# Attention and two MLPs on one core: the first MLP in five chunks of 464 and 460 tokens instead of six of 384

## The chip, the core and the metric

The kernel runs on 1 core of a Trainium2 chip, in one launch. The metric is the device time of one execution in microseconds (us). Engines: PE is TensorE's matmuls, PEld its weight loads, DVE is VectorE, ACT is ScalarE, POOL is GpSimd, SP is SyncE, which here only issues transfers. TensorE's clock has two levels, 2.4 GHz (granted clock 1.00 in the profile) and 1.2 GHz (0.50).

## What is computed

```python
attn_out = _attn_ref(q, k, v, f)            # 4 x 8 heads, 576 positions, head size 64, causal, with decay
x = attn_out.transpose(0, 2, 1, 3).reshape(2304, 512)
h = x @ w_in                                 # 512 -> 2048
g = np.maximum(0.01 * h, h)
x = g @ w_out                                # 2048 -> 512
h = x @ w2_in                                # 512 -> 1024
solu = h * softmax(h)                        # row by row
ln = (solu - mean) / sqrt(var + 1e-6) * g_ln
out = ln @ w2_out                            # 1024 -> 512
```

Inputs and result are float32. Each product is made of three passes on rounded parts: with a = a_hi + a_lo, it is a_hi b_hi + a_hi b_lo + a_lo b_hi.

## The kernel before, in words

The program is written out by hand for each engine, with semaphores between them; the order of the code is the order of the work. It has three stages: attention (32 heads in 16 pairs), the first MLP, and the second MLP in 18 tiles of 128 tokens.

**First MLP.** The 2304 tokens lie as columns of `xT` and are cut into six chunks of `CH` = 384. In each chunk PE goes through `NF` = 16 slices of the hidden layer. `hidden(cn, p, n, first)` makes one slice of h with 12 matmuls (4 depths times 3 passes, L1051), 384 columns each. ACT then writes 0.01 h to `slope_h` (L605), DVE takes the maximum into `g32` (L835), rounds it to `gh` (L839) and puts the rest into `gl` (L841). `project(cn, n, first)` adds that slice to the output with 8 matmuls on `gh` (L1067) and 4 on `gl` (L1071). PE's order is hidden(n), then project(n-1), so the activation of a slice runs beside the matmuls of its neighbours. A slice therefore is 24 matmuls. Chunk 0 is written out, chunks 1 to 4 are a loop of two rounds with two chunks in each, chunk 5 is written out.

**Inputs of a chunk.** ACT's `chunk_hi` rounds columns of `xT` into `xh` and DVE's `chunk_lo` (L750) puts the rest into `xl`; there are two buffers, taken in turn. Chunk 0's inputs are made during the last pair of attention, each later chunk's during slices 4 to 7 of the chunk before.

**Weights of the first MLP.** SP loads pieces of `w_in` and `w_out` into two raw buffers each. POOL splits `w_in` (L471, L473). DVE splits `w_out` in `split_wout(n)`: a rounding (L825) and a subtraction (L827). In chunk 0 it does so one piece at a time, just ahead of `leaky(n)` of the same slice. A raw buffer has the next but one piece loaded into it: `load_wout(n)` (L371) on SP waits until piece n-2 is split.

**Second MLP.** `hidden2` makes a tile (L1103), DVE and ACT do softmax and normalisation, `turn2` transposes (L1115), `project2` makes the output (L1127, L1130). Its weights go over raw buffers too: ACT's `weights_hi` rounds pieces of `w2_out` (L665) and POOL subtracts (L499). `RAW2` = 6 raw pieces are loaded ahead: two in the freed first input buffer, the two `win_raw` and the two `wout_raw`. The other two follow into buffers that come free, and ACT rounds them after it has stored the last chunk's output (`store_act`, L616).

Of the kernel before, what the change touches and what calls it, by code (L numbers as in the profile page):

```python
# [36 lines left out]
def mlp_attention_kernel(nc, qkT, v, f, w_in, w_out, w2_in, w2_out, g_ln, ident_in, out):  # L37
# [11 lines left out]
    CH = 384  # L49
    CHUNKS = TOK // CH  # L50
# [4 lines left out]
    assert S % 64 == 0 and HALF <= 512 and TOK % CH == 0 and CH <= S and DM == 512 and LAST == 64  # L55
# [6 lines left out]
    with ctx:  # L62
# [35 lines left out]
        wout_raw = [place(f"wout_raw{p}", [P, 512], F32) for p in range(2)]  # L98
# [5 lines left out]
        slope_h = place("slope_h", [P, CH], F32)  # L104
# [38 lines left out]
        assert (CHUNKS - 1) % 2 == 1  # L143
# [160 lines left out]
        def _(sp):  # L304
# [86 lines left out]
            for n in range(NF2):  # L391
# [5 lines left out]
                if n == 2:  # L397
                    sp.wait_ge(w2in_lo, 2 * KD)
# [111 lines left out]
        def _(act):  # L510
# [38 lines left out]
            def chunk_hi(cn, p, k):  # L549

                nc.scalar.activation(xh[p][:, k, :], xT[:, k, bass.ds(cn * CH, CH)], ACT.Copy).then_inc(xs_hi, 1)
# [10 lines left out]
            def pair(hp, first, last):  # L562
                for k in range(STEPS):
# [18 lines left out]
                    if last and k >= STEPS - KD:  # L582
                        chunk_hi(0, 0, k - STEPS + KD)
# [28 lines left out]
            def store_act(cn):  # L612

                act.wait_ge(g_used, NF * cn + NF)
                for k in (range(KD) if isinstance(cn, int) and cn == CHUNKS - 1 else (0, 2)):
                    nc.scalar.activation(xT[:, k, bass.ds(cn * CH, CH)], bank[:, 4 + k, 0:CH], ACT.Copy  # L616
                                         ).then_inc(x2_act, 1)

            def chunk(cn, p, first, last):
                for n in range(NF):  # L620
                    slope(cn, n, first)
                    if n == 0 and not first:
                        store_act(cn - 1)
                    if 4 <= n < 4 + KD and not last:
                        chunk_hi(cn + 1, 1 - p, n - 4)
# [4 lines left out]
            with act.Fori(0, (CHUNKS - 2) // 2) as m:  # L630
                chunk(2 * m + 1, 1, False, False)
                chunk(2 * m + 2, 0, False, False)
            act.wait_ge(x2_dve, 2)
            chunk(CHUNKS - 1, 1, False, True)
# [56 lines left out]
        def _(dve):  # L691
# [56 lines left out]
            def chunk_lo(cn, p, k):  # L748
                dve.wait_ge(xs_hi, KD * cn + k + 1)
                nc.vector.tensor_tensor(xl[p][:, k, :], xT[:, k, bass.ds(cn * CH, CH)], f32(xh[p][:, k, :]),  # L750
# [26 lines left out]
            def pair(hp, first, last):  # L777
                for k in range(STEPS):
# [21 lines left out]
                    if last and k >= STEPS - KD:  # L800
                        chunk_lo(0, 0, k - STEPS + KD)
# [28 lines left out]
            def leaky(cn, n, first):  # L830
                s = NF * cn + n
                dve.wait_ge(h_slope, s + 1)
                if not (first and n == 0):
                    dve.wait_ge(g_lo, s)
                nc.vector.tensor_tensor(g32[:], bank[:, hidden_bank(n), 0:CH], slope_h[:], ALU.max).then_inc(h_act, 1)  # L835
                dve.wait_ge(h_act, s + 1)
                if not (first and n < 2):
                    dve.wait_ge(g_used, s - 1)
                nc.vector.tensor_copy(gh[n % 2][:], g32[:]).then_inc(g_hi, 1)  # L839
                dve.wait_ge(g_hi, s + 1)  # L840
                nc.vector.tensor_tensor(gl[n % 2][:], g32[:], f32(gh[n % 2][:]), ALU.subtract).then_inc(g_lo, 1)  # L841

            def store_dve(cn):

                dve.wait_ge(g_used, NF * cn + NF)
                for k in (1, 3):
                    nc.vector.tensor_copy(xT[:, k, bass.ds(cn * CH, CH)], bank[:, 4 + k, 0:CH]).then_inc(x2_dve, 1)

            def chunk(cn, p, first, last):
                for n in range(NF):  # L850
                    if first:
                        split_wout(n)
                    leaky(cn, n, first)
                    if n == 0 and not first:
# [321 lines left out]
```

## Time and profile before

| | us |
|---|---|
| runs | 874.10, 876.64, 877.09 |
| median | 876.64 |
| span of the profiled execution | 874.0 |
| own time of the profiled execution | not listed apart from the runs; the fastest of them is 0.1 above its span |
| PE busy, share of the span | 844.0, 97% |
| DVE, ACT, POOL busy | 536.7, 384.4, 258.1 |
| first matmul of the first MLP, first of the second MLP | 250.67, 651.44 |

A matmul's duration in the trace (334 ns for 384 columns) contains its passage through the array, in which the next one already runs. The pace is read from the starts of successive matmuls, or from the chain of waits, which lists how long a row of them was on it.

### The profile page before, as it was taken

Reading aid. Unit: us, or ns where it says so; the run is one execution under the profiler, and the core shown is the slowest. Engines: PE = TensorE matmul, PEld = TensorE weight load, DVE = VectorE, ACT = ScalarE, POOL = GpSimd, SP = SyncE. Lnnn points to the kernel's source line nnn. Section 1 sums busy time; section 2 is a strip of 40 time slices with the busy share of each in tenths; the row PEclk is TensorE's granted clock in tenths of the full one; section 3 lists DMA queues with packets and bytes.
Section 4 is the critical chain, followed back from the end, with each engine's and each line's share of the span. In section 5 each row is a group of like instructions: output and inputs, shape, how many; then the busy total and the mean of one; then the engine's idle time right before and its main releaser. Section 6 shows DMA issues by size and latency. Waiting matters only on the chain.

```text
span 874.0 us, 15873 instructions
## 1 busy us (share of the span) xinstructions
PE 844.0 (97%) x4928; PEld 766.6 (88%) x4928; DVE 536.7 (61%) x1224; ACT 384.4 (44%) x886; POOL 258.1 (30%) x272
## 2 busy tenths in 40 slices
PE   3999999999989999999999999999999999999997
PEld 2888878888889999999989999999997888888885
DVE  5788889898888654334334333433457766666663
ACT  3888888888831111112111111111126655555553
POOL 5678787777675300000000000000643110111100
PEclk9899999999999999999999999999999999999999
DMA  7666556556434310000000000000230000000000
GB/s 155 151 144 148 140 150 143 142 142 151 108 99 143 86 36 1 1 1 1 1 3 1 1 1 1 1 1 1 90 104 1 24 25 24 24 16 20 24 25 36
DMA packets 45255, 51.62 MB, mean 59 GB/s; under 512 B 22112, under 2 KB 30432, under 8 KB 45216
## 3 DMA queue, kind: packets, MB, share of 16 engines
q1 hardware_dynamic: 45216, 51.08, 22.1%
q8 instruction: 27, 0.44, 0.2%
q14 instruction: 12, 0.10, 0.0%
HBM read 46.28 MB, written 4.79 MB: 58 GB/s over the span
## 4 chain that ended last, share of the span: by engine, by line
PE 89%; ACT 4%; DVE 3%; issue 2%; POOL 0%; DMA 0%; ACTq 0%; DVEq 0%; POOLq 0%
PE bank L1051 23%; PE bank L1067 15%; PE bank L1103 11%; PE bank L1071 8%; PE bank L1127 8%; PE bank L997 7%; PE bank L964 5%; PE bank L1130 4%; PE bank L947 3%; PE bank L951 3%; PE bank L1115 2%; ACT sc L529 1%; ACT pth L538 1%; PE bank L975 1%; DVE ptl L735 1%
## 5 line engine op out<-in xcount | busy, mean ns | idle before, releaser
L605 ACT ACTIVATE slope_h<-bank 128x384 f32<-128x384 f32 x96 | 47.3, 492 | 329.5 <-PE bank L1051 329.5
L835 DVE TENSOR_TENSOR g<-bank,slope_h 128x384 f32<-128x384 f32 x96 | 53.5, 558 | 205.8 <-ACT slope_h L605 205.8
L1051 PE MATMUL bank<-xl,winh 128*128 128x384 f32 x384 | 128.6, 335 | 1.4 <-issue 1.4
L1051 PE MATMUL bank<-xh,winh 128*128 128x384 f32 x384 | 128.8, 335 | 0.7 <-issue 0.7
L1051 PE MATMUL bank<-xh,winl 128*128 128x384 f32 x384 | 128.5, 335 | 0.0
L1067 PE MATMUL bank<-gh,wouth 128*128 128x384 f32 x384 | 128.4, 334 | 0.0
L1067 PE MATMUL bank<-gh,woutl 128*128 128x384 f32 x384 | 128.3, 334 | 0.0
L529 ACT ACTIVATE sc<-sc,negmax 128x128 f32<-128x128 f32 (+4 forms) x160 | 95.7, 598 | 28.7 <-DVE negmax L729 28.5
L471 POOL TENSOR_SCALAR w2inh<-win_raw 128x512 fp32r<-128x512 f32 x8 | 5.5, 684 | 324.2 <-PE bank L1051 321.8
L729 DVE CUSTOM_DVE_ANT_0 sc<-bank,dec 128x128 f32<-128x128 f32 (+4 forms) x160 | 85.6, 536 | 17.4 <-PE bank L964 8.9
L735 DVE TENSOR_TENSOR ptl<-bank,pth 128x128 fp32r<-128x128 f32 (+4 forms) x160 | 76.5, 478 | 10.2 <-ACT pth L538 9.3
L1071 PE MATMUL bank<-gl,wouth 128*128 128x384 f32 x384 | 82.0, 334 | 0.0
L964 PE MATMUL bank<-ident,sc 128*128 128x128 f32 (+1 forms) x480 | 76.4, 268 | 5.5 <-DVE ptl L735 3.0
L947 PE MATMUL bank<-k_hh,q_hl 128*128 128x128 f32 (+2 forms) x192 | 68.7, 358 | 12.1 <-DVE q_hl L711 10.9
L997 PE MATMUL bank<-pth,v_hl 128*128 128x288 f32 (+4 forms) x256 | 77.5, 316 | 2.6 <-DVE o_pair L745 0.5
L1051 PEld LDWEIGHTS bank<-xl,winh 128*128 128x128 f32 x384 | 72.2, 188 | 1.7 <-issue 1.7
L1051 PEld LDWEIGHTS bank<-xh,winh 128*128 128x128 f32 x384 | 72.4, 188 | 1.0 <-issue 1.0
L1067 PEld LDWEIGHTS bank<-gh,wouth 128*128 128x128 f32 x384 | 72.1, 188 | 0.2 <-DVE gh L839 0.2
L1051 PEld LDWEIGHTS bank<-xh,winl 128*128 128x128 f32 x384 | 72.3, 188 | 0.0
L1067 PEld LDWEIGHTS bank<-gh,woutl 128*128 128x128 f32 x384 | 72.1, 188 | 0.0
L538 ACT ACTIVATE pth<-bank 128x128 fp32r<-128x128 f32 (+4 forms) x160 | 68.6, 429 | 7.7 <-PE bank L964 6.4
L951 PE MATMUL bank<-k_ll,q_hl 128*128 128x128 f32 (+2 forms) x192 | 71.4, 386 | 0.0
(104 smaller groups left out, 1790.4 us busy)
## 6 DMA issues: line engine op xcount, KB each, us to landing
qk_raw<-in_qkT SPq DMA_DIRECT2D x64, 288.0 KB, 4.2
dec<-cum_scratch SPq DMA_DIRECT2D x31, 288.0 KB, 3.3
win_raw<-in_w_in SPq DMA_DIRECT2D x24, 256.0 KB, 3.0
wout_raw<-in_w_out SPq DMA_DIRECT2D x18, 256.0 KB, 2.7
out_x<-o_t SPq DMA_DIRECT2D x18, 256.0 KB, 2.0
v_raw<-in_v SPq DMA_DIRECT2D x32, 128.0 KB, 3.0
w2out_raw<-in_w_out SPq DMA_DIRECT2D x4, 256.0 KB, 2.7
v_raw<-in_v SPq DMA_DIRECT2D x32, 16.0 KB, 2.6
```

What stands on the lines that cost most here:

```text
L529: nc.scalar.activation(sc[i][:, 0:w], sc[i][:, 0:w], ACT.Exp, bias=negmax[:, k:k + 1], scale=-1.0, accum_out=sums[hh][:, i:i + 1]).then_in ...
L538: nc.scalar.activation(pt_view(pth[hh], i), turned_view(k, i), ACT.Copy).then_inc(pt_hi, 1)
L729: nc.vector.tensor_tensor_reduce(sc[i][:, 0:w], src, dec[hh][:, 0:w], -(D ** -0.5), 3e38, ALU.add, ALU.min, negmax[:, k:k + 1]).then_inc(s ...
L735: nc.vector.tensor_tensor(pt_view(ptl[hh], i), turned_view(k, i), f32(pt_view(pth[hh], i)), ALU.subtract).then_inc(pt_lo, 1)
L947: mm(o, lhs, k_hh[hh][:, c0:c1], start=True, stop=False)
L951: last = mm(o, lhs, k_ll[hh][:, c0:c1], start=False, stop=True)
L964: last = nc.tensor.transpose(bank[:, 4 + k % 2, rows * j:rows * j + rows], sc[i][0:rows, P * j:P * j + P], ident[0:rows, 0:rows])
L997: last = mm(bank[:, 6 + half, a0 - q0:HALF], v_hl[hh][:, j, :], t[hh][:, j, a0:q1], start=(j == 0 and t is pth), stop=(j == last_key and t ...
L1051: last = mm(o, w[:, n, k, :], x[:, k, :], start=(m == 0), stop=(m == len(passes) - 1))
L1067: mm(bank[:, 4 + k, 0:CH], w[:, n, P * k:P * k + P], gh[n % 2][:], start=(n == 0 and w is wouth), stop=False)
L1071: last = mm(bank[:, 4 + k, 0:CH], wouth[:, n, P * k:P * k + P], gl[n % 2][:], start=False, stop=(n == NF - 1))
L1103: last = mm(bank[:, tile_banks(p).start + half, :], x[:, k, :], w[:, k, cols], start=(k == 0 and w is w2inh and x is x2h[p]), stop=(k == K ...
```

## The change

`CHUNKS` is 5: chunk 0 has 464 columns, the others 460. Everything that had 384 columns in the first MLP takes `chunk_width(cn)`. The loops over chunks on ACT, DVE and PE are gone; all five chunks are written out. To find room, ACT writes 0.01 h straight to `g32`, where DVE then takes the maximum in place, so that ACT now waits for `gl` of the slice before. The two `wout_raw` buffers move into the `xl` of the input buffer that chunk 1 will use; chunk 0 uses the other one (`xs_parity`). Because chunk 1's `xl` may only be written when all pieces of `w_out` are split, DVE splits two pieces before slice 0, then piece n+2 ahead of slice n, and makes chunk 1's four `xl` pieces ahead of slices 14 and 15. The second MLP has five raw pieces ahead instead of six: three in the freed input buffer and the two `win_raw`.

```diff
-    CH = 384
-    CHUNKS = TOK // CH
+    CHUNKS = 5
+    CH_REST = 460
+    CH = TOK - (CHUNKS - 1) * CH_REST
...
+    def xs_parity(cn):
+
+        return (cn + 1) % 2
+
+    def chunk_width(cn):
+
+        return CH if cn == 0 else CH_REST
...
-        wout_raw = [place(f"wout_raw{p}", [P, 512], F32) for p in range(2)]
+
+        raw_at = [xs_end - KD * CH * 4]
+        wout_raw = [place(f"wout_raw{p}", [P, 512], F32, raw_at) for p in range(2)]
...
-        slope_h = place("slope_h", [P, CH], F32)
...
-        w2out_raw = [place(f"w2out_raw{p}", [P, 512], F32, xs_at) for p in range(2)] + win_raw + wout_raw
+        w2out_raw = [place(f"w2out_raw{p}", [P, 512], F32, xs_at) for p in range(3)] + win_raw
...
-                if n == 2:
+                if n == RAW2 - 2:
                     sp.wait_ge(w2in_lo, 2 * KD)
...
-            def slope(cn, n, first):
-                s = NF * cn + n
+            def slope(cn, n):
+                s, w = NF * cn + n, chunk_width(cn)
                 act.wait_ge(h_ready, s + 1)
-                if not (first and n == 0):
-                    act.wait_ge(h_act, s)
-                nc.scalar.activation(slope_h[:], bank[:, hidden_bank(n), 0:CH], ACT.Copy, scale=SLOPE).then_inc(h_slope, 1)
+                if s > 0:
+                    act.wait_ge(g_lo, s)
+                nc.scalar.activation(g32[:, 0:w], bank[:, hidden_bank(n), 0:w], ACT.Copy, scale=SLOPE).then_inc(h_slope, 1)
...
-            def chunk(cn, p, first, last):
+            def chunk(cn):
                 for n in range(NF):
-                    if first:
-                        split_wout(n)
-                    leaky(cn, n, first)
-                    if n == 0 and not first:
+                    if cn == 0 and n + 2 < NF:
+                        split_wout(n + 2)
+                    if cn == 0 and n >= NF - 2:
+                        for k in range(2 * (n - NF + 2), 2 * (n - NF + 2) + 2):
+                            chunk_lo(1, xs_parity(1), k)
+                    leaky(cn, n)
+                    if n == 0 and cn > 0:
                         store_dve(cn - 1)
...
             dve.wait_ge(x_done, PAIRS)
-            chunk(0, 0, True, False)
-            with dve.Fori(0, (CHUNKS - 2) // 2) as m:
-                chunk(2 * m + 1, 1, False, False)
-                chunk(2 * m + 2, 0, False, False)
-            chunk(CHUNKS - 1, 1, False, True)
+            for n in range(2):
+                split_wout(n)
+            for cn in range(CHUNKS):
+                chunk(cn)
...
-            def chunk(cn, p, first):
+            for cn in range(CHUNKS):
                 for n in range(NF):
-                    hidden(cn, p, n, first)
+                    hidden(cn, n)
                     if n > 0:
-                        project(cn, n - 1, first)
-                    elif not first:
-                        project(cn - 1, NF - 1, False)
-
-            chunk(0, 0, True)
-            pe.wait_ge(wout_lo, NF)
-            with pe.Fori(0, (CHUNKS - 2) // 2) as m:
-                chunk(2 * m + 1, 1, False)
-                chunk(2 * m + 2, 0, False)
-            chunk(CHUNKS - 1, 1, False)
+                        project(cn, n - 1)
+                    elif cn > 0:
+                        project(cn - 1, NF - 1)
+                if cn == 0:
+                    pe.wait_ge(wout_lo, NF)
```

DVE at the start of the first MLP, before. `xT<-bank,o_pair` is the end of attention, `wouth` and `woutl` are the two halves of a split, `g`, `gh` and `gl` are the activation of a slice:

```order
L770 TENSOR_TENSOR xT<-bank,o_pair 128x576 [waits o_done,rinv_row]
L825 CAST wouth<-wout_raw_61 128x512 [waits wout_dma0,x_done]
L827 TENSOR_TENSOR woutl<-wout_raw_61,wouth 128x512 [waits wout_hi]
L835 TENSOR_TENSOR g_70<-bank,slope_h 128x384 [waits h_slope]
L839 CAST gh_65<-g_70 128x384 [waits h_act]
L841 TENSOR_TENSOR gl_67<-g_70,gh_65 128x384 [waits g_hi]
L825 CAST wouth<-wout_raw_62 128x512 [waits wout_dma1]
```

The same place of the changed kernel (its lines are numbered anew):

```order
L784 TENSOR_TENSOR xT<-bank,o_pair 128x576 [waits o_done,rinv_row]
L839 CAST wouth<-wout_raw_61 128x512 [waits wout_dma0,x_done]
L841 TENSOR_TENSOR woutl<-wout_raw_61,wouth 128x512 [waits wout_hi]
L839 CAST wouth<-wout_raw_62 128x512 [waits wout_dma1]
L841 TENSOR_TENSOR woutl<-wout_raw_62,wouth 128x512 [waits wout_hi]
L839 CAST wouth<-wout_raw_61 128x512 [waits wout_dma0]
L841 TENSOR_TENSOR woutl<-wout_raw_61,wouth 128x512 [waits wout_hi]
L847 TENSOR_TENSOR g_69<-bank,g_69 128x464 [waits h_slope]
L851 CAST gh_65<-g_69 128x464 [waits h_act]
L853 TENSOR_TENSOR gl_67<-g_69,gh_65 128x464 [waits g_hi]
```

Two more splits stand between the end of attention and the first activation, and the third split reads buffer 61 for the second time.

ACT where the first MLP ends and the second begins, before. `w2outh` is a piece of rounded output weights, `e_t` the softmax's exponential, `xT<-bank` the store of the last chunk, `x2h` the rounded input of a later tile:

```order
L665 ACTIVATE w2outh<-wout_raw_62 128x512 [waits w2out_dma5]
L639 ACTIVATE e_t_119,st_131<-bank,st_131 128x1024 [waits mx_done]
L616 ACTIVATE xT<-bank 128x384 [waits g_used]
L616 ACTIVATE xT<-bank 128x384 x3
L665 ACTIVATE w2outh<-w2out_raw_116 128x512 [waits w2out_dma0]
L665 ACTIVATE w2outh<-w2out_raw_117 128x512 [waits w2out_dma1]
L645 ACT_TABLE_LOAD
L645 ACTIVATE st_131<-st_131 128x1 [waits st_step]
L647 ACT_TABLE_LOAD
L647 ACTIVATE st_131<-st_131 128x1 [waits ln_var]
L610 ACTIVATE x2h_112<-xT 128x512 [waits h2_ready]
```

The same place of the changed kernel:

```order
L678 ACTIVATE w2outh<-win_raw_60 128x512 [waits w2out_dma4]
L652 ACTIVATE e_t_119,st_131<-bank,st_131 128x1024 [waits mx_done]
L633 ACTIVATE xT<-bank 128x460 [waits g_used]
L633 ACTIVATE xT<-bank 128x460 x3
L678 ACTIVATE w2outh<-w2out_raw_115 128x512 [waits w2out_dma0]
L678 ACTIVATE w2outh<-w2out_raw_116 128x512 [waits w2out_dma1]
L678 ACTIVATE w2outh<-w2out_raw_117 128x512 [waits w2out_dma2]
L658 ACT_TABLE_LOAD
L658 ACTIVATE st_131<-st_131 128x1 [waits st_step]
L660 ACT_TABLE_LOAD
L660 ACTIVATE st_131<-st_131 128x1 [waits ln_var]
L627 ACTIVATE x2h_111<-xT 128x512 [waits h2_ready]
```

One rounding of a weight piece moved from ahead of the softmax to behind the store.

## Rows read from the trace of the kernel before

**Rows 1.** Busy time by engine in the steady first MLP; then TensorE's clock, DMA share, GB/s:
```profile
456.00:651.00 195.00, 195.00 (x1127) 195.00 (x1126) 80.40 (x155) 31.07 (x66) 19.18 (x19) 1.00 0.06 20
```
**Rows 2.** The chain of waits: start us, us, what; first MLP, then second:
```profile
257.90 2.08 PE bank L1051 x12
...
445.11 2.08 PE bank L1051 x12
...
679.22 5.45 PE bank L1103 x24
684.67 3.63 PE bank L1127 x16
688.30 1.82 PE bank L1130 x8
```
**Rows 3.** The same chain where the loop over chunks 1 to 4 turns back:
```profile
449.27 0.73 issue
...
451.67 1.35 issue
...
456.08 2.08 PE bank L1051 x12
```
**Rows 4.** Timeline at the first MLP's start: start us, us, engine, line, [idle before]:
```profile
253.15 0.98 DVE L827 TENSOR_TENSOR woutl<-wout_raw,wouth 128x512 fp32r<-128x512 f32 x1
...
254.16 0.34 SPq L371 DMA_DIRECT2D wout_raw<-in_w_out  x1
...
254.21 0.56 DVE L835 TENSOR_TENSOR g<-bank,slope_h 128x384 f32<-128x384 f32 x1
...
254.80 0.70 DVE L839 CAST gh<-g 128x384 fp32r<-128x384 f32 x1
...
255.55 0.19 PEld L1067 LDWEIGHTS bank<-gh,wouth 128*128 128x128 f32 x1 [0.19 <-DVE gh L839]
```
**Rows 5.** Tile wout_raw, ns min/median/max, with transfers to landing, from 248 us on:
```profile
L825 DVE CAST wouth<-wout_raw x16: 414/420/1507, 252.7 to 311.9; 128x512 fp32r<-128x512 f32 x16
L827 DVE TENSOR_TENSOR woutl<-wout_raw,wouth x16: 691/693/984, 253.1 to 312.4; 128x512 fp32r<-128x512 f32 x16
...
DMA to landing us min/median/max: 2.4/2.6/3.1
```
**Rows 6.** The same tile's transfers in the whole run:
```profile
DMA to landing us min/median/max: 2.4/2.7/6.0
```
**Rows 7.** PE's idle time early in attention, in the timeline:
```profile
22.59 0.63 PE L964 MATMUL bank<-ident,sc 128*128 128x128 f32 x4 [2.32 <-DVE ptl L735]
```
**Rows 8.** PE by stretches: us, busy, then granted clock, DMA share, GB/s:
```profile
23.50:29.50 6.00, 6.00 (x29) 0.50 0.81 194
248.50:251.50 3.00, 3.00 (x13) 0.50 0.48 138
252.00:254.00 2.00, 2.00 (x13) 1.00 0.01 3
449.00:453.00 4.00, 1.94 (x10) 1.00 0.02 4
```
**Rows 9.** Timeline between the two MLPs:
```profile
659.55 1.63 ACT L616 ACTIVATE xT<-bank 128x384 f32<-128x384 f32 x4
...
661.03 1.18 ACT L665 ACTIVATE w2outh<-w2out_raw 128x512 fp32r<-128x512 f32 x2
...
661.77 2.54 POOL L499 TENSOR_TENSOR w2outl<-w2out_raw,w2outh 128x512 fp32r<-128x512 f32 x2 [3.15 <-ACT w2outh L665]
...
665.45 1.09 PE L1115 MATMUL bank<-ident,y_t 128*128 128x128 f32 x8 [0.78 <-DVE y_t L892]
...
667.16 0.50 PE L1103 MATMUL bank<-w2inh,x2h 128*128 128x512 f32 x1 [0.62 <-POOL x2l L492]
```
**Rows 10.** DVE and POOL side by side at the end of the first MLP:
```profile
650.64 2.67 POOL L499 TENSOR_TENSOR w2outl<-w2out_raw,w2outh 128x512 fp32r<-128x512 f32 x2 [12.43 <-ACT w2outh L665]
...
650.67 1.49 DVE L839 CAST gh<-g 128x384 fp32r<-128x384 f32 x1
```
**Rows 11.** PE's last weighting of attention, in the timeline:
```profile
248.42 0.55 PE L997 MATMUL bank<-pth,v_hl 128*128 128x288 f32 x1 [0.54 <-DVE o_pair L745]
```

More of the change, by code:

```diff
@@ L54, in mlp_attention_kernel, with chunk_columns @@
     AHEAD = 4
-    assert S % 64 == 0 and HALF <= 512 and TOK % CH == 0 and CH <= S and DM == 512 and LAST == 64
+    assert S % 64 == 0 and HALF <= 512 and CH_REST <= CH <= 512 and CH <= S and DM == 512 and LAST == 64
+    def xs_parity(cn):
+        return (cn + 1) % 2
+    def chunk_width(cn):
+        return CH if cn == 0 else CH_REST
+    def chunk_columns(cn):
+        start = 0 if cn == 0 else CH + (cn - 1) * CH_REST
+        return slice(start, start + chunk_width(cn))
     cum_dram = nc.dram_tensor("cum_scratch", [HEADS, S], F32, kind="Internal").ap()
@@ L549, in chunk_hi @@
             def chunk_hi(cn, p, k):
-                nc.scalar.activation(xh[p][:, k, :], xT[:, k, bass.ds(cn * CH, CH)], ACT.Copy).then_inc(xs_hi, 1)
+                nc.scalar.activation(xh[p][:, k, 0:chunk_width(cn)], xT[:, k, chunk_columns(cn)], ACT.Copy
+                                     ).then_inc(xs_hi, 1)
             def spread_rinv(hp, hh):
@@ L614, in store_act @@
                 act.wait_ge(g_used, NF * cn + NF)
-                for k in (range(KD) if isinstance(cn, int) and cn == CHUNKS - 1 else (0, 2)):
-                    nc.scalar.activation(xT[:, k, bass.ds(cn * CH, CH)], bank[:, 4 + k, 0:CH], ACT.Copy
+                for k in (range(KD) if cn == CHUNKS - 1 else (0, 2)):
+                    nc.scalar.activation(xT[:, k, chunk_columns(cn)], bank[:, 4 + k, 0:chunk_width(cn)], ACT.Copy
                                          ).then_inc(x2_act, 1)
-            def chunk(cn, p, first, last):
+            for cn in range(CHUNKS):
+                last = cn == CHUNKS - 1
                 for n in range(NF):
-                    slope(cn, n, first)
-                    if n == 0 and not first:
+                    slope(cn, n)
+                    if n == 0 and cn > 0:
                         store_act(cn - 1)
                     if 4 <= n < 4 + KD and not last:
-                        chunk_hi(cn + 1, 1 - p, n - 4)
+                        chunk_hi(cn + 1, xs_parity(cn + 1), n - 4)
+                    if last and n == 7:
+                        act.wait_ge(x2_dve, 2)
                     if last and 8 <= n < 10:
                         tile_hi(n - 8, n - 8)
-            chunk(0, 0, True, False)
-            with act.Fori(0, (CHUNKS - 2) // 2) as m:
-                chunk(2 * m + 1, 1, False, False)
-                chunk(2 * m + 2, 0, False, False)
-            act.wait_ge(x2_dve, 2)
-            chunk(CHUNKS - 1, 1, False, True)
             def softmax(t, p):
@@ L1035, in _, with hidden @@
                     weigh(PAIRS - 1, 1, half, j)
-            def hidden(cn, p, n, first):
-                s = NF * cn + n
+            def hidden(cn, n):
+                s, w, p, first = NF * cn + n, chunk_width(cn), xs_parity(cn), cn == 0
                 if first:
@@ L1047, in hidden, with project @@
                     pe.wait_ge(x_done, PAIRS)
-                o = bank[:, hidden_bank(n), 0:CH]
-                passes = [(w, x, k) for k in range(KD) for w, x in ((winh, xh[p]), (winl, xh[p]), (winh, xl[p]))]
-                for m, (w, x, k) in enumerate(passes):
-                    last = mm(o, w[:, n, k, :], x[:, k, :], start=(m == 0), stop=(m == len(passes) - 1))
+                o = bank[:, hidden_bank(n), 0:w]
+                passes = [(wt, x, k) for k in range(KD) for wt, x in ((winh, xh[p]), (winl, xh[p]), (winh, xl[p]))]
+                for m, (wt, x, k) in enumerate(passes):
+                    last = mm(o, wt[:, n, k, :], x[:, k, 0:w], start=(m == 0), stop=(m == len(passes) - 1))
                 last.then_inc(h_ready, 1)
-            def project(cn, n, first):
-                s = NF * cn + n
+            def project(cn, n):
+                s, c, first = NF * cn + n, chunk_width(cn), cn == 0
                 pe.wait_ge(g_hi, s + 1)
@@ L1070, in project @@
                 for k in range(KD):
[L1071 removed]
+                    last = mm(bank[:, 4 + k, 0:c], wouth[:, n, P * k:P * k + P], gl[n % 2][:, 0:c],
                               start=False, stop=(n == NF - 1))
                 last.then_inc(g_used, 1)
[L1075 removed]
+            for cn in range(CHUNKS):
                 for n in range(NF):
[L1077 removed]
+                    hidden(cn, n)
                     if n > 0:
[L1079 to L1088 removed]
+                        project(cn, n - 1)
[3 more added lines that the diff above has]
+                    pe.wait_ge(wout_lo, NF)
             def hidden2(t, p):
```

44 lines of the change are left out of this document (20 added, 24 removed).

## The prediction

> **What bounds the kernel now.** I read the busy times by stage first. In the steady first MLP PE has no idle time at all, at the full clock, while DVE is busy 80 of 195 us [rows 1]. So in this stage only PE's pace, and the holes at its edges, make time. The chain of waits gives the pace. From the hidden slice at 257.90 to that at 445.11 lie 45 slices: 187.21/45 = 4.160 us, and 4.160/24 = 173.3 ns a matmul of 384 columns. In the second MLP 48 matmuls of 512 columns take 5.45 + 3.63 + 1.82 = 10.90 us, or 227.1 ns each [rows 2]. A column at 2.4 GHz is 0.417 ns, so 384 columns are 160.0 ns and 512 are 213.3: what is left, 13.3 and 13.8 ns, hardly depends on the width. Third, I looked for holes. There is one where the loop over the chunks turns back: PE stands in "issue", waiting for no engine [rows 3]. Fourth, the timeline at the stage's two edges, because the change reorders DVE at the one and ACT at the other.
>
> **The change, part by part.** The sum is made against the profiled execution, with a span of 874.0 us.
>
> *Fewer matmuls on the same columns.* Six chunks are 6 x 16 x 24 = 2304 matmuls, five are 1920; the columns stay. On the straight line between 384 and 512 columns [rows 2], a matmul of 464 takes 173.3 + 80 x 0.420 = 206.9 ns and one of 460 takes 205.3. The last slice's 12 projections follow the second MLP's first matmuls and only fill PE's hole of 0.78 us before the transposes [rows 9]: they cost 12 x 32 ns = 0.38 us more there and nothing at the end. So I count 2292 x 173.3 = 397.2 against 384 x 206.9 + 1524 x 205.3 = 392.3: **-4.9 us**. With a fixed 13.3 ns at every width it would be -5.5.
>
> *The loop.* From 445.11 to 456.08 are 10.97 us for two slices of 4.16 [rows 2, 3]: 2.65 us are lost, once, since the loop has two rounds. Straight code before and after it shows no such hole [rows 1]. **-2.65**; the other end is 0, if longer straight code stalls as well. The loops of ACT and DVE are beside PE and cost nothing either way.
>
> *The start of the first MLP.* Here the change adds a wait. PE makes hidden slices 0 and 1, then needs `gh` of slice 0; before, it waited 0.19 us for it, so DVE was just in time, with one split ahead of the activation [rows 4]. Now three splits stand there, and the third needs its raw buffer loaded anew. SP issues that load only when the first split is over, at 254.16; it lands 2.6 us later (2.4 to 3.1) [rows 4, 5]. The second split fits in between. From 256.8: rounding 0.42 and subtraction 0.69 [rows 5], the maximum 0.56 and the rounding to `gh` 0.70 [rows 4], each of the last two some 0.08 longer for 80 more columns, and about 0.1 between instructions: `gh` at 259.4, and 259.6 if one of them is held up beside POOL. PE's two slices grow by 24 x 33.6 ns = 0.8 us and end near 256.3. The hole is 259.6 - 256.3 = **+3.3 us**; ends 2.6 (earliest landing, nothing held up) and 3.9 (latest, held up). Later slices have no hole: each gives DVE 24 x 0.207 = 5.0 us for one split and one activation, some 2.9 us together, and their pieces are loaded by then. Behind the held DVE only PE waits; ACT's new wait for `gl` has half a slice of room.
>
> *The clock.* PE fell to 1.2 GHz early in attention, after 2.32 us of idle time [rows 7], and stayed there for over 6 us; it fell again at the end of attention and was back by 252 [rows 8]. It did not fall where 4.0 us held 1.94 us of matmuls [rows 8]. A hole of 3.3 us is longer than the first, and whole. I expect a fall, of the shorter kind: some 3.3 us at half speed, in which half the work is left undone, **+1.6**. Ends: 0 and 1.7 in this case.
>
> *The passage to the second MLP.* ACT stores the last chunk, rounds two weight pieces, and its chain ends in POOL's `x2l`, on which PE waits at 667.16 [rows 9]. The store's four copies are 76 columns wider: at most 1.63/4/384 = 1.06 ns a column, 0.3 us together. One more piece is rounded there, 1.18/2 = 0.59. That is +0.9. POOL must also subtract a third piece, 2.54/2 = 1.27 us [rows 9], ahead of `x2l`. Its three pieces, from about 662.1, would end near 665.9, and `x2l`, taken as 1.27 long too, would start at 667.16 - 1.27 + 0.9 = 666.8: by that order alone the third piece hides. But DVE and POOL get in each other's way: a rounding on DVE took 1.49 us instead of 0.7 or less when POOL's subtraction had started just before it [rows 4, 10]. I take **+1.0**, ends 0.9 and 1.4. The Trainium skill, "SBUF — State Buffer", section "Who interferes with whom", says that the port pair which DVE and GpSimd share is an exclusive lock that the first comer holds for its whole instruction; the trace agrees as far as the 1.49 us go. By that rule DVE's normalisation of tile 0 would slip between two of POOL's pieces, `x2l` would come half a microsecond later still, and the sum would be 0.4 us higher.
>
> *The end of attention.* DVE's four `xl` pieces are 80 columns wider, and DVE is what PE waits for at 248.42 [rows 11]. A column costs between (0.693 - 0.56)/128 = 1.04 ns and 0.56/384 = 1.46 ns [rows 4, 5]: 4 x 80 of them are **+0.3** (to 0.5).
>
> *Together:* -4.9 - 2.65 + 3.3 + 1.6 + 1.0 + 0.3 = -1.35 us on 874.0. The three runs' median of 876.64 is 2.6 above that span, for reasons that one trace does not show; I put the difference on the median: 876.64 - 1.35 = **875.3 us**.
>
> **The rivals.**
>
> *The clock holds.* The hole is there, but the clock stays up, as it did at 449 to 453 us [rows 8]. For it: PE is dense on both sides of the hole. Against: the fall after 2.32 us [rows 7]. -1.35 - 1.6 = -2.95: 873.7. With every cheap end (-5.5, 2.6, 0.9, 0.3) it is -4.4: 872.3.
>
> *The first slice is not held up.* If the third piece's load or the splits cost PE next to nothing, both hole and fall go: -4.9 - 2.65 + 1.0 + 0.3 = -6.25: 870.4. For it: little but that loads sometimes land at 2.4. Against: in the listed order the load can't start before the first split is over.
>
> *Slower: the third piece lands late.* A transfer into this buffer once took 6.0 us [rows 6]. Then the hole is 6.7 us, and the clock may stay low for 6 us as it did from 23.5 on [rows 8], +3.0: -4.9 - 2.65 + 6.7 + 3.0 + 1.0 + 0.3 = +3.5: 880.1. It decides from a landing 1.35 us later than counted, near 4 us. Against: from 248 us on none took over 3.1 [rows 5].
>
> *The hole of the loop stays.* If straight code of five chunks must also be fetched in pieces that come late, 2.65 us come back: 877.9. Against: chunk 0 and the last chunk are straight code without holes.
>
> *No fixed part.* If a matmul's 13 ns grew with its columns, the pace would be 173.3/384 = 0.451 ns a column and the first term 0: 880.2. The 512-column rows speak against it, they would take 231 ns. The Trainium skill, "TensorE: Matmul & The Clock Gate", section "Back-to-back issue gap", gives a fixed part of only 2.5 ns at the full clock, which speaks against this change: 384 matmuls fewer would be worth 1.0 us, and the time 879.2. The trace disagrees with 13.3 and 13.8 ns.
>
> **How the numbers follow.** Forecast 0.46 (its own range 873.8 to 876.5), clock holds 0.25, not held up 0.13, late landing 0.08, loop 0.05, no fixed part 0.03. A measurement of this kernel can tell about 0.5%, 4.4 us, from no change. Faster by more, under 872.3: the third case, half of the next one's cheap end, and a little for the spread of the runs: 0.24. Slower by more, over 881.0: the late landing with the higher ends elsewhere, 0.07. Within: 0.69. The range runs from 870.4 to 878.3, which takes in the third case's centre and the loop's and leaves out most of the late landing and the last rival.
>
> **What would show it.** Hidden slices should follow each other every 4.93 us (24 x 205.3 ns) without the hole in "issue". PE should idle about 3.3 us before its first `gh` matmul, and the wait must end on DVE, whose third split waits for a transfer; the granted clock should be 0.50 for some 3 us behind it. Between the MLPs the wait for `x2l` should be about 1 us later after the last hidden slice. The prediction is wrong if the first activation comes before 257.5, if a slice takes less than 4.88 or more than 4.98 us, or if the clock stays up.

## The result: slower by 1.0%, and the profile after

| | before | after |
|---|---|---|
| median of 4 runs each | 876.16 us | 885.76 us |
| ratio, 95% interval | | 1.0104 [1.0082, 1.0126] |
| profiled execution: span | 874.0 us | 885.1 us |
| first hidden matmul | 250.67 | 252.33 (+1.66) |
| from there to the second MLP's first matmul | 400.76 | 407.63 (+6.9) |
| from there to tile 2's first matmul | 15.73 | 16.68 (+0.95) |
| from there to tile 3's first matmul | 11.82 | 13.42 (+1.6) |
| from there to the end | 195.0 | 195.0 |

The forecast was 875.3 us, with a range to 878.3. The profiled execution after took 886.89 us, the longest of its four runs. A run's time stands 1.8 us above the span of its profile (886.89 over 885.1 here).

**The steady pace.** First the chain of waits of the changed kernel in chunk 0 (464 columns), then in the chunks of 460; start, us and what, as in [rows 2]:

```profile
272.66 2.52 PE bank L1067 x12
...
328.28 2.54 PE bank L1067 x12
...
343.43 2.52 PE bank L1067 x12
...
418.83 2.52 PE bank L1067 x12
```

Eleven slices lie between the first two starts: 55.62/11 = 5.056 us, 210.7 ns a matmul. Fifteen lie between the last two: 75.40/15 = 5.027 us, 209.4 ns. The forecast had 206.9 and 205.3. Less 0.417 ns a column, 17.3 and 17.8 ns are left over, where [rows 2] gave 13.3 and 13.8. So the matmul term is 384 x 210.6 + 1524 x 209.5 - 397.2 = +2.9 us (with the means over all slices) where -4.9 was counted: off by 7.8 us. Neither holes nor the clock explain it: PE's busy time by stretches (us, busy and count, granted clock, DMA share, GB/s) answers to [rows 1, 8]:

```profile
262.70:267.00 4.30, 4.30 (x11) 0.50 0.32 79
267.50:650.00 382.50, 382.50 (x1826) 1.00 0.08 23
676.90:680.30 3.40, 3.40 (x9) 0.50 0.00 0
```

From 267.5 to 650 PE is busy without a gap at the full clock. The hole of the loop [rows 3] is gone. The other two rows show the two places where the clock was at its lower level.

**The start of the first MLP.** The chain after, and behind it the two waits of PE (in total, times, longest) that grew:

```profile
254.34 0.85 DVE wouth L839
...
255.22 1.67 DVE woutl L841
...
256.90 2.48 DMA wout_raw<-in_w_out
...
261.14 1.51 DVE gh L851
...
262.69 3.46 PE bank L1083 x8
266.15 1.44 PE bank L1087 x4
...
270.13 1.68 PE bank L1083 x8
271.82 0.84 PE bank L1087 x4
```
```profile
PE bank L1083 <- DVE gh L851: 4.4, 1, 4.4
...
PE bank L1114 <- POOL x2l L508: 2.2, 1, 2.2
```

This is the forecast mechanism: the third split waits for a load that could not start before the first split was over. Before, PE waited 0.19 us [rows 4]; now 4.4. The first split took 0.85 + 1.67 us where [rows 4, 5] have 0.42 and 0.98, and the rounding to `gh` 1.51 where they have 0.70. Behind the hole, eight projections took 3.46 us and four 1.44, against 1.68 and 0.84 a slice later: 2.4 us lost at clock 0.50. Together: 2.9 - 2.65 + 4.2 + 2.4 = 6.9, the whole growth of the first MLP.

**The end of attention.** The same three matmuls near the end of attention, before and after, in the timeline (start us, us, what):

```profile
241.16 0.52 PE L964 MATMUL bank<-ident,sc 128*128 128x128 f32 x3
```
```profile
242.44 0.52 PE L980 MATMUL bank<-ident,sc 128*128 128x128 f32 x3
```

Of the +1.66 of the first hidden matmul, 1.28 was there already, in code that the change leaves alone. From these matmuls to the first hidden one it is 9.51 us before and 9.89 after, 0.38 more.

**The passage.** The chain between the MLPs after, beside [rows 9]:

```profile
668.14 1.89 ACT xT L633 x4
...
675.32 1.27 POOL x2l L508
...
676.63 7.35 PE bank L1114 x24
```

In the chain before, the same 24 matmuls of tile 2:

```profile
667.16 5.74 PE bank L1103 x24
```

What `x2l` needs, `x2h` from ACT (before, then after) and POOL's free hands (the late pieces after, ns min/median/max):

```profile
665.15 0.61 ACT L610 ACTIVATE x2h<-xT 128x512 fp32r<-128x512 f32 x1
```
```profile
674.51 0.61 ACT L627 ACTIVATE x2h<-xT 128x512 fp32r<-128x512 f32 x1
```
```profile
L515 POOL TENSOR_TENSOR w2outl<-w2out_raw,w2outh x3: 1258/1297/2277, 670.6 to 674.1; 128x512 fp32r<-128x512 f32 x3
```

The third tile comes 0.95 us later after the first one. Counted from the first tile's first matmul, `x2h` ends after 14.32 us before and after 15.16 now: 0.84 of the 0.95 are ACT's, with its wider stores and one more rounding. `x2l` began 0.08 us behind it before and 0.20 after: POOL's late pieces add the other 0.12. One of the three took 2.28 us instead of 1.3, beside DVE's normalisation of tile 0 (`y_t`, 1.36 us from 671.63). Not foreseen was what follows: the 24 matmuls of tile 2 take 7.35 us instead of 5.74, at clock 0.50 from 676.9 to 680.3. That is the 1.6 us from tile 2 to tile 3.

### The profile page after: what moved, and what is told of

Read it like the earlier page. It is cut to its first block, busy times and chain, and to the rows that moved or that the text cites. A ratio compares the mean times of both kernels' runs of the same rounds, so it can differ in the third digit from the quotient of the medians.

```text
span 885.1 us, 14610 instructions
## 1 busy us (share of the span) xinstructions
PE 851.5 (96%) x4544; PEld 731.4 (83%) x4544; DVE 525.5 (59%) x1170; ACT 380.7 (43%) x864; POOL 257.0 (29%) x272
## 4 chain that ended last, share of the span: by engine, by line
PE 91%; DVE 3%; ACT 2%; issue 1%; DMA 1%; POOL 1%; DVEq 0%; ACTq 0%
PE bank L1067 22%; PE bank L1083 15%; PE bank L1114 11%; PE bank L1013 8%; PE bank L1087 8%; PE bank L1138 7%; PE bank L980 6%; PE bank L963 4%; PE bank L967 4%; PE bank L1141 4%; PE bank L1126 2%; PE bank L991 1%; PE bank L966 1%; DMA dec<-cum_scratch 1%; POOL w2outl L515 0%
## 5 line engine op out<-in xcount | busy, mean ns | idle before, releaser
L622 ACT ACTIVATE g<-bank 128x460 f32<-128x460 f32 (+1 forms) x80 | 44.4, 555 | 340.3 <-PE bank L1067 332.8
L847 DVE TENSOR_TENSOR g<-bank,g 128x460 f32<-128x460 f32 (+1 forms) x80 | 51.0, 638 | 223.7 <-ACT g L622 223.7
L1083 PE MATMUL bank<-gh,wouth 128*128 128x460 f32 (+1 forms) x320 | 120.2, 376 | 4.4 <-DVE gh L851 4.4
L1083 PE MATMUL bank<-gh,woutl 128*128 128x460 f32 (+1 forms) x320 | 119.6, 374 | 0.0
L1067 PE MATMUL bank<-xh,winl 128*128 128x460 f32 (+1 forms) x320 | 119.5, 373 | 0.0
L1067 PE MATMUL bank<-xl,winh 128*128 128x460 f32 (+1 forms) x320 | 119.0, 372 | 0.0
L1067 PE MATMUL bank<-xh,winh 128*128 128x460 f32 (+1 forms) x320 | 118.8, 371 | 0.0
L742 DVE CUSTOM_DVE_ANT_0 sc<-bank,dec 128x128 f32<-128x128 f32 (+4 forms) x160 | 85.6, 536 | 17.3 <-PE bank L980 8.9
L1087 PE MATMUL bank<-gl,wouth 128*128 128x460 f32 (+1 forms) x320 | 80.5, 373 | 0.0
L1083 PEld LDWEIGHTS bank<-gh,wouth 128*128 128x128 f32 x320 | 60.6, 189 | 12.5 <-DVE gh L851 4.8
L1013 PE MATMUL bank<-ptl,v_hl 128*128 128x288 f32 (+4 forms) x256 | 66.9, 290 | 0.0
L1087 PEld LDWEIGHTS bank<-gl,wouth 128*128 128x128 f32 x320 | 60.6, 189 | 7.2
```

Of the source, the lines that this page charges most:

```text
L742: nc.vector.tensor_tensor_reduce(sc[i][:, 0:w], src, dec[hh][:, 0:w], -(D ** -0.5), 3e38, ALU.add, ALU.min, negmax[:, k:k + 1]).then_inc(s ...
L1013: last = mm(bank[:, 6 + half, a0 - q0:HALF], v_hl[hh][:, j, :], t[hh][:, j, a0:q1], start=(j == 0 and t is pth), stop=(j == last_key and t ...
L1067: last = mm(o, wt[:, n, k, :], x[:, k, 0:w], start=(m == 0), stop=(m == len(passes) - 1))
L1083: mm(bank[:, 4 + k, 0:c], w[:, n, P * k:P * k + P], gh[n % 2][:, 0:c], start=(n == 0 and w is wouth), stop=False)
L1087: last = mm(bank[:, 4 + k, 0:c], wouth[:, n, P * k:P * k + P], gl[n % 2][:, 0:c], start=False, stop=(n == NF - 1))
```

## Experiments

The theory after the result has four parts: a matmul's part beyond its columns is larger at 460 and 464 than at 384 and 512 (W, the width); the order of the splits makes the hole and the clock's fall; the late weight pieces hold up the third tile; the loop's hole is real and gone. The rivals are that the wide chunks pay for their place in memory, not for their width, or that the long straight code or another stage slows PE.

**The pace by itself.** `ruler` is the kernel before, with rows of 48 matmuls of one width each behind its last output; they read weights that are there, and their results go nowhere. It and `ruler_2` below ran once each.

```diff
+            ruler = [(w, 512, 0) for w in (384, 512, 400, 416, 432, 448, 456, 460, 464, 468, 472, 480, 488, 496, 504, 508)]
...
+            for r, (w, stride, at) in enumerate(ruler):
+                for m in range(48):
+                    x0 = stride * (m % 4) + at
+                    mm(bank[:, (m // 12) % 4, 0:w], weight[:, P * (m % 24):P * (m % 24) + P], moving[:, x0:x0 + w],
+                       start=(m % 12 == 0), stop=(m % 12 == 11))
```

> The kernel before, with 25 rows of 48 matmuls added behind its last one, at full clock and with a weight load each: widths 384, 512, 400, 416, 432, 448, 456, 460, 464, 468, 472, 480, 488, 496, 504, 508 from aligned starts, then 460, 464, 480 at starts as far apart as they are wide, 384 with starts 464 apart, 384, 384 and 464 and 512 with starts shifted by 16, 4, 16 and 16 columns, and 384 again. Theory W (the width itself sets the fixed part of a matmul): 384 takes 173.3 ns, 512 takes 227, and 460 and 464 take 209.5 and 210.6 from aligned starts too, that is 3 to 5 ns above the straight line (205.3 and 206.9); 480 and 448 tell whether only some widths are dear. Theory L (the place of the rows in memory sets it): 460 and 464 take 205.3 and 206.9 from aligned starts, and more only where the starts are 460 or 464 apart, where 384 with starts 464 apart becomes dearer as well. Theory C (neither; the order of the code in the changed kernel): all widths lie on the line.

PE by stretches; each begins at the first start of a width and ends at that of the next, so that its length over 48 is the pace (the count in brackets also has neighbours that reach in). In this order 384, 512, 460 and 464 columns:

```profile
868.84:877.19 8.35, 8.35 (x50) 1.00 0.09 33
877.19:888.11 10.92, 10.92 (x50) 1.00 0.00 0
...
934.94:944.96 10.02, 10.02 (x49) 1.00 0.00 0
944.96:954.99 10.03, 10.03 (x50) 1.00 0.01 2
```

That is 173.9, 227.5, 208.8 and 208.9 ns. The straight line from 384 to 512 gives 205.7 at 460 and 207.4 at 464: both lie above it, by 3.1 and 1.5 ns, away from the kernel, its buffers and its waits. In the kernel they lie 4.2 and 3.7 ns above it. Most widths of this run and of `ruler_2`, ns a matmul and what is left after 0.417 ns a column:

```
columns   256   264   304   352   376   384   400   416   432   448   456   460   464   472   480   488   496   504   512
pace    119.7 120.1 137.8 159.9 173.2 173.9 180.1 188.3 195.5 202.9 208.6 208.8 208.9 213.2 216.9 225.7 223.3 227.0 227.5
left     13.0  10.1  11.1  13.3  16.5  13.9  13.5  14.9  15.5  16.2  18.6  17.1  15.6  16.6  16.9  22.3  16.7  17.0  14.2
```

What is left is 10 to 15 ns up to 400 columns (but 16.5 at 376) and 14.2 at 512; between them it is 15 to 22. `ruler_2` asks whether a common start, one weight tile or one bank cures it, and looks under 384:

```diff
-            ruler = [(w, 512, 0) for w in (384, 512, 400, 416, 432, 448, 456, 460, 464, 468, 472, 480, 488, 496, 504, 508)]
+            ruler = [(w, 512, 24, 4) for w in (384, 256, 264, 272, 288, 304, 320, 336, 352, 368, 376, 380, 388, 392, 512, 460)]
+            ruler += [(464, 0, 24, 4), (460, 512, 1, 4), (464, 512, 24, 1), (384, 512, 24, 1), (460, 464, 24, 1), (512, 512, 24, 1),
+                      (448, 512, 24, 4), (384, 512, 24, 4)]
```

> The kernel before with 24 more rows of 48 matmuls behind its last one: widths 384, 256, 264, 272, 288, 304, 320, 336, 352, 368, 376, 380, 388, 392, 512 and 460 from aligned starts; 464 with all reads at one start; 460 with one weight tile loaded every time; 464, 384, 460 (starts 464 apart) and 512 with all results in one bank; 448 and 384 again. If widths that are multiples of 128 are the cheap ones, 256 has a fixed part of 13 to 14 ns as 384 and 512 have, and the widths between have 15 to 19. If the fixed part rises with the width and only 512 is an exception, all widths up to 392 have 13 to 14. If reads or weight loads meet in memory, one start or one weight tile brings 464 and 460 back to 206.9 and 205.3 ns; otherwise they stay at 209 to 210.

464 columns from one start took 210.0 ns, into one bank 210.0; 460 with one weight tile 206.8. That leaves 15 to 17 ns: none comes down to the 13 to 14 of 384. The same plain row of 460 took 208.8 in the one run and 206.9 in the other, so a single figure is good to some 2 ns; at 460 the rows show 1.1 to 3.1 of the kernel's 4.2 ns. Why the part grows between 400 and 512 stays open.

**Width against layout.** `six_in_after` is the changed kernel cut into six chunks of 384 again, in rows that still lie 464 columns apart.

```diff
-    CHUNKS = 5
-    CH_REST = 460
-    CH = TOK - (CHUNKS - 1) * CH_REST
+    CHUNKS = 6
+    CH_REST = 384
+    CH = 464
```

> The changed kernel with six chunks of 384 columns instead of five; buffers stay 464 columns wide, everything else as changed. Theory W: slices follow each other every 4.16 us again, as before (24 x 173.3 ns), and the first MLP loses its 2.9 us: against the changed kernel about -2.5 us, since two of its hidden slices at the start are also shorter and the hole there grows by 0.8. About 882.5 to 883.5 where the changed kernel has 885.8. Theories L and C: slices stay above 4.16 us by the 3 to 5 ns a matmul that the wider ones have, 4.25 us, and the time rises to about 891.

Median 882.74 us, ratio to before 1.0059 [1.0044, 1.0075]. Five slices of its chain:

```profile
343.64 2.10 PE bank L1068 x12
345.74 1.41 PE bank L1084 x8
...
349.95 1.39 PE bank L1084 x8
...
364.64 2.10 PE bank L1068 x12
```

21.00/5 = 4.200 us; over all slices the mean is 174.9 ns a matmul, 1.6 more than in the kernel before. The ruler points the same way: 384 columns with starts 464 apart took 175.0, against 173.4 to 173.9 in its plain rows. So the total went down as theory W has it, but not by the slices: 2304 x 174.9 = 403.0 us against 384 x 210.6 + 1536 x 209.5 = 402.7 in the changed kernel. In this layout five wide chunks and six narrow ones cost the same, and that the total met the forecast of theory W is chance. The first MLP takes 407.6 us in both profiles: the hole is 3.1 us instead of 4.4 and some 0.5 us less is lost behind it, but the low clock at the end of attention lasts 3.9 us into the stage instead of 1.4, and the matmuls take 0.7 us more. The shorter span comes from ahead of the first MLP (1.7 us) and from the passage.

The distance of the rows can't be all of it. Each row of eight projections reads one row of one buffer, `gh[0]` or `gh[1]` in turn, and in steady running they alternate between 1.39 and 1.41 us: 173.4 ns a matmul from one buffer, the pace before, and 176.6 from the other (means over the stage). In the kernel before, all of them took 1.39. In the changed kernel they alternate too, 1.67 and 1.69 us:

```profile
345.95 1.67 PE bank L1083 x8
...
350.98 1.69 PE bank L1083 x8
```

There it is 209.1 and 211.1 ns, so that even the better buffer stays 3.8 ns above the line. The loss of 7.8 us is thus of two kinds, which the runs part only at 384 columns: the place of the operands in memory (1.6 ns x 2304 = 3.7 us there) and a width with a larger remainder.

**The order of the splits.** `splits_in_step` is the changed kernel with one split ahead of each of the first activations, as before; `splits_ahead` is the kernel before with the changed order alone.

```diff
-            for n in range(2):
-                split_wout(n)
...
-                    if cn == 0 and n + 2 < NF:
-                        split_wout(n + 2)
+                    if cn == 0:
+                        for piece in SPLITS[n]:
+                            split_wout(piece)
```

> The changed kernel, but DVE splits one piece of the output weights ahead of each of the slices 0 to 3, two ahead of slices 4 and 5, then one ahead of each up to 13. If the hole at the start of the first MLP (4.45 us before the first projection) comes from the three splits and the load between them, it shrinks to under 0.5 us, TensorE's clock doesn't fall there, and the time goes from 885.8 to about 879 (-4.2 for the hole and -2.2 for the stretch at half clock behind it). If the hole has another cause (the first slice's own inputs, the new wait of ACT), it stays.

> The kernel before with the splits of the output weights moved as in the change (two pieces before slice 0, then piece n+2 ahead of slice n), six chunks of 384, loops and buffers as before. If the hole at the start comes from this order alone, the first projection waits 3.3 to 5 us for DVE, TensorE's clock falls behind it in most executions, and the time rises by 4.5 to 7 us over the kernel before (877): 881.5 to 884. If it comes from the longer rows or from ACT's wait, the time stays at 877.

`splits_in_step`: 878.94 us, ratio 1.0020 [1.0011, 1.0030], 6.8 us under the changed kernel's median, 7.4 by the two ratios. Its chain runs from the 24 hidden matmuls straight into the projection, and no low clock follows (the 24 take 7.01 us because the low clock of the end of attention lasted to 255.4; DVE was early all the same, it waited 1.9 us for the first slice of h):

```profile
251.36 7.01 PE bank L1068 x24
258.38 1.67 PE bank L1084 x8
```

`splits_ahead`: 880.8 us, ratio 1.0058 [1.0036, 1.0079]. The new order alone costs the kernel before 4.9 us:

```profile
253.60 2.79 DMA wout_raw<-in_w_out
...
258.07 0.37 DVE gh L839
...
258.48 2.93 PE bank L1069 x8
261.41 0.99 PE bank L1073 x4
264.51 1.39 PE bank L1069 x8
265.89 0.69 PE bank L1073 x4
```

PE waits 3.2 us and then loses 2.93 + 0.99 - 1.39 - 0.69 = 1.8 us at the low clock. So the hole follows the order of the splits from both sides.

**The loop.** `loops_out` is the kernel before with its loops over the chunks written out on PE, ACT and DVE, and nothing else.

```diff
-            with pe.Fori(0, (CHUNKS - 2) // 2) as m:
-                chunk(2 * m + 1, 1, False)
-                chunk(2 * m + 2, 0, False)
+            for cn in range(1, CHUNKS - 1):
+                chunk(cn, cn % 2, False)
```

> The kernel before with its loops over chunks written out and nothing else. If the 2.65 us at the turn of the loop are fetching of the loop's first instructions, they go and nothing else changes: 873.5 where before has 876.2. If long straight code stalls as well, the holes are spread elsewhere and the time stays at 876.

873.56 us, ratio 0.9962 [0.9948, 0.9976]: 3.6 us less than before, and the slices run through where the loop turned:

```profile
447.12 2.08 PE bank L1049 x12
...
455.44 2.08 PE bank L1049 x12
```

Two slices in 8.32 us. The term of -2.65 us was right, and it was the one gain in the change. The Trainium skill, "Runtime: NRT & Kernel Launch", section "Instruction fetch mechanics", says that a taken branch to code that is no longer at hand makes the engine wait for its fetch; the hole of [rows 3] and its absence here agree.

**One raw buffer fewer.** `raw_five` is the kernel before with five raw pieces of `w2_out` instead of six.

```diff
-        w2out_raw = [place(f"w2out_raw{p}", [P, 512], F32, xs_at) for p in range(2)] + win_raw + wout_raw
+        w2out_raw = [place(f"w2out_raw{p}", [P, 512], F32, xs_at) for p in range(2)] + win_raw + wout_raw[:1]
```

> The kernel before with five raw pieces of the second MLP's output weights ahead instead of six, so that ACT rounds three pieces behind the store instead of two. If one more piece there is what makes the passage longer, the distance from the first matmul of the second MLP's tile 0 to that of tile 2 grows from 15.7 us to 16.3 to 16.8; if the passage is set elsewhere it stays at 15.7. The time is 877 to 878.5 then, too little to tell from its spread.

One run, 875.77 us. From the first tile to the third 16.37 us instead of 15.73, so the third late piece costs 0.64 by itself. `x2h` ends 14.84 us behind the first tile's first matmul, 0.52 later than before, so most of it is ACT's third rounding. The last stores took 1.52 us here and 1.89 in the changed kernel, which is the rest of the 0.95. POOL's last piece took 2.27 us, where those of [rows 9] took 1.27.

```profile
L499 POOL TENSOR_TENSOR w2outl<-win_raw,w2outh x1: 2267/2267/2267, 663.6 to 663.6; 128x512 fp32r<-128x512 f32 x1
```
```profile
664.97 0.61 ACT L610 ACTIVATE x2h<-xT 128x512 fp32r<-128x512 f32 x1
```

**Other widths.** `widths_mixed` is `splits_in_step` with chunks of 512, 384, 512, 384 and 512: widths that had been measured, with rows 512 and 384 columns apart. To find room it has four raw pieces of `w2_out`.

```diff
-    CH_REST = 460
-    CH = TOK - (CHUNKS - 1) * CH_REST
+    WIDTHS = (512, 384, 512, 384, 512)
+    ROWS = (384, 512)
```

> The changed kernel with the splits in step, but chunks of 512, 384, 512, 384 and 512 columns instead of 464 and four of 460: still five chunks and 1920 matmuls, and rows of the buffers as wide as their chunk. The first input buffer is smaller, so two raw pieces of the second MLP lie there instead of three (RAW2 is 4). If 460 and 464 are dear by their width, the slices take 5.45 us (24 x 227.1 ns) and 4.16 us, the matmuls 1152 x 227.1 + 768 x 173.3 = 394.7 us instead of 384 x 210.6 + 1536 x 209.5 = 402.7: -8.0, and +0.6 to +1.0 for the piece that ACT rounds later. From 878.9 to about 871.5, which is below the kernel before and below the one with only its loops written out (873.6). If the number of chunks or the new order costs the time and not the width, it stays at 879.

872.12 us, ratio 0.9964 [0.9937, 0.9991]. Slices of 512 and of 384:

```profile
303.51 2.72 PE bank L1069 x12
...
308.95 2.72 PE bank L1069 x12
...
381.37 2.08 PE bank L1069 x12
...
385.53 2.08 PE bank L1069 x12
```

5.44 and 4.16 us, 226.7 and 173.3 ns: within 0.4 ns the paces of [rows 2]. Five chunks then do save time: 1152 x 226.7 + 768 x 173.3 = 394.3 us against 2304 x 173.3 = 399.3, 5.0 us. But four late pieces instead of three lengthen the passage: PE waits 3.6 us for `x2l`.

**The passage.** In the changed kernel (`passage_in_step`) and in `widths_mixed` (`best`), ACT makes `x2h` of the third tile right behind the last store, and POOL its `x2l` ahead of the late weight pieces. ACT's code; on POOL `split_tile(2, 0)` moves in the same way:

```diff
             store_act(CHUNKS - 1)
-            for n in range(RAW2, NF2):
+            tile_hi(2, 0)
+            for n in range(RAW2, 6):
                 weights_hi(n)
             guess(0, 0)
+            for n in range(6, NF2):
+                weights_hi(n)
```

> The changed kernel; only the order of the passage is new: ACT rounds x2h of tile 2 right behind the last store and the late pieces of the second output weights behind it, POOL makes x2l of tile 2 ahead of its late weight pieces. Theory P (the third late piece on POOL, 1.67 us each beside DVE, is what the third tile waits for, and the wait costs the clock): the third tile's first matmul comes straight behind the transposes, the wait of 2.2 us goes and so do the 1.9 us at the low clock behind it: 4.1 us less than the changed kernel, some 881.7, ratio to the kernel before near 1.0057. Rival Q (DVE's softmax and normalisation bound the passage, POOL only ends last): the wait stays at some 2 us and ends on DVE or on a weight piece, the time stays within 1 us of 885.8.

881.08 us, ratio 1.0054 [1.0040, 1.0068]: 4.7 us under the changed kernel's median, 4.4 by the two ratios. The chain at the start of its third tile, behind the transposes:

```profile
669.57 0.87 PE bank L1131 x8
670.44 5.47 PE bank L1119 x24
```

Neither wait nor low clock is left; from the first tile to the third it is 14.2 us. So the late pieces ahead of the third tile cost the wait and the clock, and theory Q is refuted. That POOL's pieces are what it waits for, as theory P has it, is not shown: the edit moved ACT's `x2h` forward as well, and in the changed kernel `x2l` began only 0.20 us behind that.

Up to the passage this run executes the same instructions as the changed kernel, so its start of the first MLP shows that hole a second time:

```profile
252.04 0.44 DVE wouth L844
...
252.50 0.99 DVE woutl L846
...
253.51 2.48 DMA wout_raw<-in_w_out
...
259.29 2.62 PE bank L1088 x8
```

Here the first split took 0.44 + 0.99 us instead of 0.85 + 1.67, so that the load could leave 1.1 us sooner after the split began. The low clock of the end of attention lasted to 253.5, 3.5 us into the stage instead of 1.4, which kept PE at its first two slices some 1.1 us longer. Both shorten the wait: PE waited 2.4 us instead of 4.4, and eight projections took 2.62 us instead of 3.46. The first hidden matmul stood at 250.03, not 252.33. So the same code has a hole between 2.4 and 4.4 us, and the end of attention moves by 2 us from run to run.

> Chunks of 512, 384, 512, 384 and 512 columns, loops written out, splits one per slice, and the passage in the new order. If the pieces add up: widths_mixed measured 872.1; its third tile waits 3.6 us and runs 2 us at the low clock, which go: 867, ratio 0.990. If the wait only moves to the weight pieces that POOL now makes later: 870 to 872.

869.46 us, ratio 0.9915 [0.9902, 0.9929]: faster than both kernels, by 7.0 and 16.3 us, and 2.5 more than the 867 of the sum. From the first tile to the fourth it takes 28.1 us where `widths_mixed` took 31.7, so 3.6 us went where 5.6 had been counted, and in part the wait only moved. In its passage PE now waits longest for DVE's `ytl`, the second half of the first tile's transposed activation:

```profile
PE bank L1148 <- DVE ytl L920: 1.1, 1, 1.1
```

## Why the prediction was wrong

**Fewer matmuls: the failed step.** "On the straight line between 384 and 512 columns" was the mis-sized term. -4.9 us was counted, +2.9 measured. The two ends were right (the ruler gives 173.9 and 227.5), and the sentence that the remainder "hardly depends on the width" was true of these two widths alone. It is 17.3 to 17.8 ns in the changed kernel. At a constant 13.3 ns the term would be -5.5, as the prediction says; 4.0 ns more on 384 matmuls and 4.5 on 1524 cost 8.4, and that makes the +2.9. The prediction's own sign was met: a slice took 5.03 and 5.06 us, more than its 4.98. The rival "no fixed part", which gives 0 for this term, had 3 chances in 100 and came nearest, though even it falls 2.9 us short; the argument against it was again the row at 512. With two widths known, the range had to allow a remainder off the line, and mine only went from the line to a constant 13.3. How much of the larger remainder is the width's and how much the operands' new place in memory stays open at 460 columns, and so does the reason for both. The Trainium skill, "TensorE: Matmul & The Clock Gate", section "Back-to-back issue gap", has one fixed part of 2.5 ns for all widths, for a matmul by itself; the 10 to 22 ns measured here in rows of them disagree in size and in its being fixed.

**The loop.** Right, -2.65.

**The start.** The mechanism was right in each link. The size was +3.3 with ends 2.6 and 3.9; measured 4.2 more than before here, and 2.2 more in `passage_in_step`. I had the first split at the length that it had before; when POOL holds it up, 1.1 us come on top. The rounding to `gh` was held up as well, 1.51 us in both runs where I had 0.78 and 0.2 more for everything held up. The Trainium skill, "SBUF — State Buffer", section "Who interferes with whom", has the first comer hold the port pair that DVE and GpSimd share; the trace agrees: POOL's subtraction beside the first split's second half began at 254.99 in the changed kernel, ahead of DVE's at 255.22, which then took 1.67 us; in `passage_in_step` it began at 253.03, behind DVE's at 252.50, which took 0.99, and itself took 1.60 instead of 1.27.

**The clock.** +1.6 expected, 2.4 measured here, 1.8 in `splits_ahead`. It was the likeliest case, and the rival that the clock holds is refuted in every run that has the hole.

**The passage.** +1.0 expected, +0.95 measured, through the third piece and the wider stores as said: 0.84 by ACT's `x2h`, for which 0.9 was counted. DVE's normalisation did come between two of POOL's pieces, so that they ended at 675.19 and no longer a microsecond before `x2l` could start; the prediction had 0.4 us more for that case, and it cost some 0.1, since `x2h` came no sooner than 675.12. What the step left out is the clock behind the longer wait, 1.6 us; `splits_in_step` had the same wait of 2.2 us without it, while in `six_in_after` 1.3 us were enough, so this part comes and goes.

**The end of attention.** +0.3 expected, and right: from the three matmuls at 242.44 to the first hidden one it is 9.89 us instead of 9.51 in the changed kernel, and 9.89 in `passage_in_step` and `splits_in_step` too, which have the same width. The other 1.28 us of this pair's +1.66 came earlier, in code that is the same; in `passage_in_step` the three stood at 240.14, a microsecond sooner than before.

Summed up: 7.8 for the pace, 0.9 for the hole, 0.8 for the clock there, 1.6 for the clock in the passage and 1.4 for attention, nearly all of it a difference between runs of the same code, make 12.5 on top of -1.35; the spans differ by 11.1. The medians differ by 9.6. Of the 2.6 us that the prediction found between span and median, 1.8 stand between the two in every run here.

## What to carry to other kernels

Measure the pace of the very width that is planned, with a row of matmuls appended to the kernel: between two known widths the remainder per matmul can be larger than at either, and where a cut saves few matmuls, 4 ns on each of the others eat the gain. A buffer's new place can cost as well, so measure it where it will lie. When a buffer of two is reused, prefetching more than two pieces ahead puts a whole load on the path. And a short wait of TensorE is to be priced with the clock that may fall behind it.

## What was not expected

- The remainder of a matmul is not monotonous: 13.9 ns at 384 columns, 18.6 at 456, 22.3 at 488, 14.2 at 512.
- The place of the operands in memory changes the pace of the same matmul: 384 columns took 173.3 ns in the layout before and 174.9 in the new one, there 173.4 or 176.6 by the buffer; in the ruler 175.6 with starts shifted by 4 columns, 173.4 shifted by 16.
- At the low clock the remainder vanishes: 464 columns follow each other every 386 to 387 ns, which is 464/1.2.
